# The second layer's first product by seven products of quarters, through DRAM, with the sums on VectorE

## What was changed

The second layer runs in two phases. In the first, the 2304 tokens are three blocks of 768. In each block h = y @ w2_in is split in halves of the tokens (384), of the contracted features and of the hidden features, and for each of eight pairs of hidden blocks the four quarters of the result come from seven products of sums of quarters (Strassen's in Winograd's form). Each product is six matmuls with 384 columns; a pair (the 24 values of `p`) has 42. GpSimd makes the sums ahead of the products, for the tokens once in a block and for the weights once in all; ScalarE and VectorE cut them into parts, with GpSimd making the rest for three of the seven sums of tokens. Behind the products ScalarE copies two of them out of PSUM and VectorE makes the seven additions; then the exponential (ScalarE), the clipping (GpSimd, where VectorE did it before) and the maximum (VectorE) follow for each quarter, and the result goes to DRAM. In the second phase the result is loaded again, tile by tile, cut into parts, and `elu_down` runs alone. The output weights are cut in the third block.

```diff
+    TB = 384
+    NB = TOK // (2 * TB)
+    PAIR = U2 // 2
+    NP = NB * PAIR
+    PRODUCTS = range(7)
+    LO_POOL = 4
...
+            def y_early_sums(b):
+                for q in range(2):
+                    pool.wait_ge(s_ysrc[q], 16 * b + 16)
+                    nc.gpsimd.tensor_tensor(y_fp(b, 2, q), y_src(q, 0, 1), y_src(q, 0, 0), ALU.subtract
+                                            ).then_inc(s_ysum, 1)
+                    nc.gpsimd.tensor_tensor(y_fp(b, 3, q), y_src(q, 1, 1), y_src(q, 0, 1), ALU.subtract
+                                            ).then_inc(s_ysum, 1)
+            def y_t2(b):
+                for q in range(2):
+                    pool.wait_ge(s_ysum, 8 * b + Y_SUM[2][q])
+                    if b == 0:
+                        pool.wait_ge(s_ylo, q + 1)
+                    nc.gpsimd.tensor_tensor(y_fp(b, 1, q), y_src(q, 1, 1), y_tmp(q), ALU.subtract).then_inc(s_ysum, 1)
+            def y_t4(b):
+                for q in range(2):
+                    pool.wait_ge(s_ysum, 8 * b + Y_SUM[1][q])
+                    if b == 0:
+                        pool.wait_ge(s_ylo, 2 * 2 + q + 1)
+                    else:
+                        pool.wait_ge(s_alo, 7 * PAIR)
+                    nc.gpsimd.tensor_tensor(y_fp(b, 5, q), y_src(q, 1, 0), y_fp(b, 1, q), ALU.subtract
+                                            ).then_inc(s_ysum, 1)
+            def y_lo(b, k):
+                for q in range(2):
+                    pool.wait_ge(s_yhi, 14 * b + 2 * k + q + 1)
+                    nc.gpsimd.tensor_tensor(y_op(k, q, 1), y_fp(b, k, q), y_op(k, q, 0).bitcast(F32), ALU.subtract
+                                            ).then_inc(s_yplo, 1)
+            def w_sums(j):
+                need(pool, s_alo, 7 * j)
+                for i in pair_load(j):
+                    pool.wait_ge(s_w[i], 16 * ((C_2 + 2 * j + 1) // 4) + 16)
+                nc.gpsimd.tensor_tensor(w_fp(j, 2), w_src(j, 1, 0), w_src(j, 1, 1), ALU.add).then_inc(s_wsum, 1)
+                nc.gpsimd.tensor_tensor(w_fp(j, 3), w_src(j, 0, 0), w_src(j, 1, 0), ALU.subtract).then_inc(s_wsum, 1)
+                pool.wait_ge(s_wsum, 4 * j + W_SUM[2])
+                nc.gpsimd.tensor_tensor(w_fp(j, 1), w_fp(j, 2), w_src(j, 0, 0), ALU.subtract).then_inc(s_wsum, 1)
+                pool.wait_ge(s_wsum, 4 * j + W_SUM[1])
+                pool.wait_ge(s_alo, 7 * j + 2 + 1)
+                nc.gpsimd.tensor_tensor(w_fp(j, 6), w_src(j, 0, 1), w_fp(j, 1), ALU.subtract).then_inc(s_wsum, 1)
+            def below(p, row, col):
+                e = exp_block(row, col)
+                pool.wait_ge(s_ex, 4 * p + EXP_AT[row, col])
+                nc.gpsimd.tensor_scalar(e, e, 1.0, -1.0, ALU.min, ALU.add).then_inc(s_em, 1)
...
+            for p in range(NP + 1):
+                b, j = divmod(p, PAIR)
+                if p > 0:
+                    below(p - 1, 0, 1)
+                if p == NP:
+                    break
+                if j == 0 and b > 0:
+                    y_lo(b, 5)
+                    y_lo(b, 6)
+                if b == 0 and j in CUT_A2:
+                    w_sums(CUT_A2[j])
+                if b + 1 < NB and j == 4:
+                    y_early_sums(b + 1)
+                if b + 1 < NB and j == 5:
+                    y_t2(b + 1)
+                    y_t4(b + 1)
+                if b == NB - 1:
+                    for c in CUT_OUT.get(j, []):
+                        pool.wait_ge(s_m, 7 * (PAIR * b + (2 * (c - C_OUT) + 1) // 7 + 1))
+                        pool.wait_ge(s_w[c % 4], 16 * (c // 4) + 16)
+                        nc.gpsimd.tensor_scalar(part_slot(c)[:, 0], stage[:, c % 4], 1.0, 1.0, ALU.mult, ALU.mult
+                                                ).then_inc(s_ohi, 1)
+                below(p, 0, 0)
+                if j == PAIR - 1 and b + 1 < NB:
+                    y_lo(b + 1, 4)
+                below(p, 1, 1)
+                below(p, 1, 0)
...
+            def y_hi(b, k):
+                if b > 0:
+                    act.wait_ge(s_m, 7 * (PAIR * b - 1) + k + 1)
+                for q in range(2):
+                    if k in Y_SUM:
+                        act.wait_ge(s_ysum, 8 * b + Y_SUM[k][q])
+                    else:
+                        act.wait_ge(s_ysrc[q], 16 * b + 16)
+                    if b == 0:
+                        if k < 3:
+                            act.wait_ge(s_val, U1)
+                        else:
+                            released(act, 2 * (k - 3) + q)
+                    nc.scalar.copy(y_op(k, q, 0), y_fp(b, k, q)).then_inc(s_yhi, 1)
+            def w_hi(j):
+                for k in PRODUCTS:
+                    if k in W_SUM:
+                        act.wait_ge(s_wsum, 4 * j + W_SUM[k])
+                    else:
+                        for i in pair_load(j):
+                            act.wait_ge(s_w[i], 16 * ((C_2 + 2 * j + 1) // 4) + 16)
+                    released(act, Y_SLOTS + (7 * j + k) // 2)
+                    nc.scalar.copy(w_op(j, k, 0), w_fp(j, k)).then_inc(s_ahi, 1)
+            def exp(p, row, col):
+                need(act, s_elu, 4 * (p - 1) + EXP_AT[row, col])
+                if (row, col) == (1, 1):
+                    act.wait_ge(s_c, 2 * p + 2)
+                else:
+                    act.wait_ge(s_u, 5 * p + {(0, 0): U_11, (1, 0): U_21, (0, 1): U_12}[row, col])
+                src = out_block(p, row, col)
+                nc.scalar.activation(exp_block(row, col), src, ACT.Exp).then_inc(s_ex, 1)
...
+            for p in range(NP + 1):
+                b, j = divmod(p, PAIR)
+                if p > 0:
+                    exp(p - 1, 0, 1)
+                if p == NP:
+                    break
+                act.wait_ge(s_m, 7 * p + 1)
+                need(act, s_gst[p % 2][0], 16 * (p // 2))
+                nc.scalar.copy(out_block(p, 0, 0), ps[:, bank(p, 0), 0:TB]).then_inc(s_v, 1)
+                if j == 0 and b > 0:
+                    y_hi(b, 6)
+                ahead = j == PAIR - 1 and b + 1 < NB
+                if ahead:
+                    y_hi(b + 1, 0)
+                    y_hi(b + 1, 1)
+                act.wait_ge(s_m, 7 * p + 3)
+                need(act, s_gst[p % 2][1], 16 * (p // 2))
+                nc.scalar.copy(out_block(p, 1, 1), ps[:, bank(p, 2), 0:TB]).then_inc(s_v, 1)
+                if p == 0:
+                    take_y(len(ORDER1) - 1)
+                if b == 0 and j in CUT_A2:
+                    w_hi(CUT_A2[j])
+                if ahead:
+                    y_hi(b + 1, 2)
+                    y_hi(b + 1, 3)
+                exp(p, 0, 0)
+                exp(p, 1, 1)
+                if ahead:
+                    y_hi(b + 1, 4)
+                exp(p, 1, 0)
+                if ahead:
+                    y_hi(b + 1, 5)
             for tj in range(len(ORDER2)):
                 w = TILES[ORDER2[tj]][1]
                 for u in range(U2):
                     n = U2 * tj + u
-                    r = n % 2
-                    act.wait_ge(s_h, n + 1)
-                    nc.scalar.activation(sig[:, r, 0:w], ps[:, r, 0:w], ACT.Exp).then_inc(s_e, 1)
-                    act.wait_ge(s_g2, n + 1)
-                    nc.scalar.copy(hid[:, r, 0, 0:w], gval[:, r, 0:w]).then_inc(s_g2hi, 1)
-                    if u == 0:
-                        if tj == 0:
-                            take_y(len(ORDER1) - 1)
-                        else:
-                            take_out(tj - 1)
-                    if X_UNIT <= u < X_UNIT + NK and tj + 1 < len(ORDER2):
-                        cut_x(FIRST2 + tj + 1, u - X_UNIT)
+                    act.wait_ge(s_gld[n % 4], 16 * (n // 4) + 16)
+                    hid_free(act, n)
+                    nc.scalar.copy(hid[:, n % 2, 0, 0:w], xp[:, n % 4 // 2, n % 2, 0:w]).then_inc(s_g2hi, 1)
+                    if u == 0 and tj > 0:
+                        take_out(tj - 1)
...
+            def y_lo(b, k):
+                for q in range(2):
+                    dve.wait_ge(s_yhi, 14 * b + 2 * k + q + 1)
+                    cut_lo(y_op(k, q, 1), y_fp(b, k, q), y_op(k, q, 0)).then_inc(s_ylo, 1)
+            def w_lo(j):
+                for k in PRODUCTS:
+                    dve.wait_ge(s_ahi, 7 * j + k + 1)
+                    cut_lo(w_op(j, k, 1), w_fp(j, k), w_op(j, k, 0)).then_inc(s_alo, 1)
+            def add(p, dst, first, k):
+                dve.wait_ge(s_m, 7 * p + k + 1)
+                nc.vector.tensor_tensor(dst, ps[:, bank(p, k), 0:TB], first, ALU.add).then_inc(s_u, 1)
+            def elu(p, row, col):
+                dve.wait_ge(s_em, 4 * p + EXP_AT[row, col])
+                o = out_block(p, row, col)
+                nc.vector.tensor_tensor(o, o, exp_block(row, col), ALU.max).then_inc(s_elu, 1)
...
+                        if j - 4 in range(LO_POOL):
+                            y_lo(0, j - 4)
+                        if j in CUT_A:
+                            w_lo(CUT_A[j])
+            for p in range(NP + 1):
```

(209 more changed lines are left out.)

198 lines of the change are left out of this document (122 added, 76 removed).

## The program it belongs to

```python
# attention on (4, 8, 576, 64): decay from cumsum(log f), causal softmax, times v
x = attention(q, k, v, f)                # then laid out as (2304, 512)
# first layer: w_gate, w_val (512, 1536), w_out (1536, 512)
y = (sigmoid(x @ w_gate) * (x @ w_val)) @ w_out
# second layer: w2_in (512, 2048), w2_out (2048, 512)
h = y @ w2_in
g = where(h > 0, h, exp(minimum(h, 0)) - 1)
out = g @ w2_out                         # (2304, 512), all float32
```

## Baseline

| | before |
|---|---|
| median of three runs | 1092.0 us (1091.3 to 1092.2) |
| the profiled execution, its span | 1092.45 us, 1090.7 us |
| TensorE matmul busy | 1069.0 us (98%) |
| VectorE busy | 520.6 us (48%) |
| ScalarE busy | 436.0 us (40%) |
| GpSimd busy | 302.2 us (28%) |
| HBM read, written | 78.72 MB, 28.39 MB |
| granted TensorE clock, mean | 0.995 |

### Profiler output for the unedited kernel

How to read it: one execution, slowest core, us unless ns; L and a number is a source line. 1 busy time by engine, 2 the same in 40 slices (tenths; PEclk the granted TensorE clock), 3 DMA queues, 4 the chain that set the end, 5 groups by cost and what they waited for, 6 DMA issues and landing times.

```text
span 1090.7 us, 15390 instructions
## 1 busy us (share of the span) xinstructions
PE 1069.0 (98%) x5666; PEld 916.5 (84%) x5666; DVE 520.6 (48%) x1080; ACT 436.0 (40%) x934; POOL 302.2 (28%) x521
## 2 busy tenths in 40 slices
PE   4999999999999999999999999999999999999998
PEld 4998888888888888888899888888888888888897
DVE  4688777777662553433231344443343333343343
ACT  3777777777773222222221121222222222222232
POOL 2789887877762421000010122100000000000000
PEclk8999999999999999999999999999999999999999
DMA  5677788888753734222130343310100020010010
GB/s 121 163 197 205 189 219 213 210 209 207 208 146 99 232 88 143 70 97 77 49 107 2 96 136 87 97 30 0 50 29 0 1 73 1 1 54 1 1 39 20
DMA packets 124378, 108.11 MB, mean 99 GB/s; under 512 B 64080, under 2 KB 86608, under 8 KB 124304
## 3 DMA queue, kind: packets, MB, share of 16 engines
q1 hardware_dynamic: 123248, 106.88, 35.7%
q10 hardware_dynamic: 1056, 0.26, 0.1%
HBM read 78.72 MB, written 28.39 MB: 98 GB/s over the span
## 4 chain that ended last, share of the span: by engine, by line
PE 92%; DVE 3%; DMA 2%; ACT 1%; issue 1%; POOL 1%; SPq 0%; DVEq 0%; POOLq 0%
PE ps L992 19%; PE ps L994 19%; PE ps L993 18%; PE ps L1111 18%; PE ps L987 5%; PE ps L968 5%; PE ps L952 2%; PE ps L953 2%; PE ps L1005 2%; PE ps L930 2%; DVE pt L756 1%; DMA stage<-in_moe_w_gate_dram 1%; ACT pt L649 1%; DVE wgo L756 1%; PE ps L982 0%
## 5 line engine op out<-in xcount | busy, mean ns | idle before, releaser
L993 PE MATMUL ps<-acts,wgo 128*128 128x512 f32 (+1 forms) x460 | 169.2, 368 | 0.0
L994 PE MATMUL ps<-acts,wgo 128*128 128x512 f32 (+1 forms) x460 | 169.2, 368 | 0.0
L992 PE MATMUL ps<-acts,wgo 128*128 128x512 f32 (+1 forms) x460 | 169.1, 368 | 0.0
L756 DVE TENSOR_TENSOR hid<-gval,hid 128x512 fp32r<-128x512 f32 (+1 forms) x140 | 92.1, 658 | 90.1 <-ACT hid L743 51.5
L992 PE MATMUL ps<-acts,wv 128*128 128x512 f32 (+1 forms) x340 | 131.7, 387 | 0.0
L1111 PE MATMUL ps<-wgo,hid 128*128 128x512 f32 x540 | 130.8, 389 | 0.0
L994 PE MATMUL ps<-acts,wv 128*128 128x512 f32 (+1 forms) x340 | 125.7, 370 | 0.0
L993 PE MATMUL ps<-acts,wv 128*128 128x512 f32 (+1 forms) x340 | 125.4, 369 | 0.0
L741 ACT ACTIVATE sig<-ps 128x512 f32<-128x512 f32 (+1 forms) x80 | 44.4, 555 | 198.6 <-PE ps L994 198.6
L898 DVE TENSOR_SCALAR sig<-sig 128x512 f32<-128x512 f32 (+1 forms) x80 | 32.1, 401 | 186.3 <-ACT sig L741 186.3
L1111 PEld LDWEIGHTS ps<-wgo,hid 128*128 128x128 f32 x540 | 100.7, 188 | 20.5
(11 more groups left out here) (80 smaller groups left out, 1844.9 us busy)
## 6 DMA issues: line engine op xcount, KB each, us to landing
decay<-cum_scratch SPq DMA_DIRECT2D x64, 288.0 KB, 4.7
xp<-x_scratch SPq DMA_DIRECT2D x48, 256.0 KB, 4.1
x_scratch<-xo SPq DMA_DIRECT2D x64, 144.0 KB, 2.9
val_scratch<-gval SPq DMA_DIRECT2D x36, 256.0 KB, 2.7
vbuf<-val_scratch SPq DMA_DIRECT2D x36, 256.0 KB, 2.7
stage<-in_moe_w_out_dram SPq DMA_DIRECT2D x28, 256.0 KB, 4.1
rawv<-in_v_dram SPq DMA_DIRECT2D x32, 128.0 KB, 2.5
y_scratch<-yev SPq DMA_DIRECT2D x4, 1024.0 KB, 5.2
```

The costliest lines, as they stand in the source:

```text
L756: return nc.vector.tensor_tensor(dst, src, hi_part.bitcast(F32), ALU.subtract)
L992: nc.tensor.matmul(o, w(0), x(0), start=start, stop=False)
L993: nc.tensor.matmul(o, w(0), x(1), start=False, stop=False)
L994: return nc.tensor.matmul(o, w(1), x(0), start=False, stop=stop)
```

## Expected

The prediction took VectorE to have no room left beside TensorE, about 7.3 us a pair: 24 x 7.3 + 29 + 4 = 208 us against 199, +9 us less a little for buffering, so 1099 us, between 1079 and 1118.

## Measured

New time over old: 1.0811, so slower.

| | before | after |
|---|---|---|
| median | 1091.65 us (1090.82 to 1092.2) | 1180.33 us (1178.51 to 1181.46) |
| ratio, 95% interval | | 1.0811 (1.0793 to 1.083) |
| profiled execution, its span | 1092.45 us, 1090.7 us | 1179.43 us, 1177.6 us |

The kernel became slower by 88.7 us, the two profiled executions differ by 86.9 us of span. The new first phase runs from 688.6 to 975.6 us of the trace, 287 us with 2.8 us of the first layer's last matmuls in it, where the first product took 199 us before: 85 us more. The second phase takes 198.8 us for the matmuls that the prediction put at 198 us. The loss lies in the first phase.

A forecast was written before the change was run, and what follows sets the result against it.

The forecast's parts named there:

- TensorE would be relieved of 23 us: First product on TensorE: 960 matmuls costing 199 us become 24 x 42 of 384 columns costing 176 us, 23 us less.
- The time would go the other way, because what follows the seven products does not fit beside them: First product: added work, mostly on VectorE, brings it to 208 us against 199, or +9 us, less a little for buffering.
- The clip would take under 0.63 us: Clipping of the exponential, ahead of the first quarter's maximum: under 0.63 us.
- One wait of 0.6 us a pair, at the first maximum: VectorE's first-quarter maximum waits in order for exponential and clipping, one addition filling in: some 0.6 us idle per pair.
- VectorE would be full at 7.1 to 7.4 us a pair: Seven additions and four maxima, 6.5 us, plus idling: VectorE needs 7.1 to 7.4 us where TensorE needs 7.33.
- Other work in the queues would cost 29 us and the border 4 us: Weights, copying out, block changes and output weights in VectorE's queue: about 29 us, some hidden; TensorE idle between phases: about 4.
- 5 us or more was forecast for a change: Each of the two changes of block in the first phase: 5 us or more with its waits on GpSimd.
- The output weights, forecast at 12 us: Output weights in VectorE's queue in the third block: 16 x 0.74 = 12 us.
- The rival: VectorE catches up within pairs, TensorE stays the bound at 176 us, about 12 us of stalls: 1081 us; no chance given.

## Afterwards

### Why the forecast had the direction and not the size

The main cause of the loss is the clip of the exponential, min with 1 and then add -1, that the change moved from VectorE to GpSimd. It takes GpSimd 1.49 us for 128x384, and the four clips of a pair stand one after the other in a ring with the exponential and VectorE's additions: the fifth addition of a pair frees its first exponential, that frees the first clip, and the last clip frees the last maximum, which stands in VectorE's queue ahead of the next pair's additions. With the clips left out the kernel took 1090.4 us in place of 1180.3 us: 89.9 us, as much as the whole loss of 88.7 us.

Part of that came by way of TensorE's clock. In the first phase of the change as it stands 138 matmuls followed the last after some 0.32 us in place of 0.174 us, 20 us in all, at a mean granted clock of 0.90; without clips 24 did, 3.7 us in all, at 0.97. They stand behind TensorE's waits, and most of those went with the clips; what the lower clock costs by itself no run shows.

- *TensorE would be relieved of 23 us.* Right. A matmul of 384 columns follows the last after 0.174 us, forecast 0.175, and a pair needs 7.3 us of them.
- *The time would go the other way, because what follows the seven products does not fit beside them.* Right in direction: forecast 1099 us, measured 1180 us. The direction did not hang on the misread clip, since with an operation of the assumed length in its place the kernel was still slower than before (1120 us); but the reason given, a VectorE that is full in every pair, is not what the runs show.
- *The clip would take under 0.63 us.* This is the step that failed. The figure was read from GpSimd multiplying 448 columns by a scalar, an operation of the same name and of like shape; the kernel before has no minimum on GpSimd whose row could have been read. With two multiplications in the clip's place GpSimd did take 0.57 to 0.65 us, and the kernel 1120.1 us; so 60 us hang on that one reading. (Without any operation there it took another 29.6 us less: so much an operation of 0.6 us still costs there, by its own time and by the sums and weights that stand in GpSimd's queue ahead of it. No run parts the two.) With four kinds of operation side by side, those with a minimum took 1.44 and 1.79 us and those with multiply or add alone 0.51 and 0.54 us. The Trainium skill, in "GPSIMD Engine Reference", section 4.1 (Engine selection), puts an operation of GpSimd with one input at roughly line rate. The two multiplications (0.51 to 0.65 us) agree with that better than the minimum (1.44 us) does; for the minimum the measurement decides.
- *One wait of 0.6 us a pair, at the first maximum.* This failed with it. All four clips lie on the way round: from fifth addition to fifth addition a pair takes 9.80 us, 5.86 us of that in the clips, and VectorE waits for GpSimd 1.76 us at the first maximum and 0.61 us at two more. GpSimd's 43% of busy time and its 3.94 us of idleness in every pair hid that, as a share does when an engine's idle time is spent waiting for the engines that wait for it.
- *VectorE would be full at 7.1 to 7.4 us a pair.* Wrong for a pair, nearer for the phase. Its operations were counted at 0.55 us and 0.04 us between; in fact the next starts 0.47 us after an operation of 0.55 us (725.26, 725.74, 726.21 in the trace after), and without clips a pair's eleven took 5.73 us, 0.19 us of it waiting, so VectorE has room in a pair. Over the whole first phase without clips it was busy for 182.1 of 198.9 us, so there is little room for other work. Only when the clip was put back on VectorE was it full, busy for 94.5 of 100 us, and the kernel took 1124.7 us: 34 us more than without clips, for 96 clips at some 0.36 us each.
- *Other work in the queues would cost 29 us and the border 4 us.* Too small. With two multiplications in the clip's place, as short as was assumed, the kernel still took 1120 us, 21 us over the forecast. There a pair alone took 7.28 us, but the five pairs up to and through a change of block took 47.15 us, 10.7 us over five alone, where 5 us or more was forecast for a change; and the border of the phases kept TensorE idle for 9.3 us (13.2 us in the change as it was), because cutting the first block of the second phase stands in VectorE's queue behind the last pair's four maxima. The output weights, forecast at 12 us, came out near it: the six pairs beside their cutting took 56.5 us, 12.8 us over six alone.
- *The rival: VectorE catches up, TensorE stays the bound, 12 us of stalls, 1081 us.* Nearer to what is left when the clip is out of the way: 176 us of matmuls, 15.2 us of waits and some 3.5 us more for matmuls at half the clock, 1090 us. So most of the 23 us are given back at the changes of block and the border even with no clip, and the seven products gain 1.2 us there. That part was read from the trace of the run without clips; no run took the changes of block away.

VectorE is also held up by GpSimd directly, beside the clips and at the changes of block. A maximum of two operands in SBUF takes it 0.56 us alone and 0.85 us beside a clip, while the additions that take one operand from PSUM stay at 0.55 us. The Trainium skill names this contention in "GPSIMD Engine Reference", section 8 (Key points): the two engines share interfaces to SBUF, and VectorE's instructions with two SBUF inputs contend. The trace agrees, 0.56 against 0.85 us.

### What to carry to other kernels

Before an operation is moved to another engine, find that very operation, with its ALU function and not only its name and shape, in a trace of that engine; where there is none, the estimate is open, here by a factor of 2.4 (1.49 us for 0.63 us). Then follow one unit of the loop round all the engines until it comes back to the same instruction: the durations on that way, not an engine's busy share, are the least time of the loop. And when the price of a faster product is work on engines that were idle, add up what else stands in their queues at the changes of block, for most of the gain of 23 us was gone there before the clip was counted.

### What the runs showed of the hardware

- GpSimd's tensor_scalar on 128x384 in float32: 0.51 us for multiply and add, 0.51 to 0.65 us for two multiplications, 1.44 us for a minimum alone, 1.49 us for minimum and add in a run of its own kind, 1.79 us for the same right behind a minimum alone. Why the last differs is open.
- VectorE's tensor_tensor with two operands in SBUF: 0.56 us alone, 0.85 us beside GpSimd's clip, 1.34 us beside GpSimd's subtraction of two tensors; with one operand in PSUM 0.55 us throughout.
- In the run without clips TensorE's matmuls of 384 columns followed each other after 0.32 us behind a wait of 3.78 us (granted clock 0.50 from 761 to 765 us, the level of 1.2 GHz) and then after 0.174 us again (0.99 from 765 to 771 us, the level of 2.4 GHz); behind a wait of 1.29 us shortly before they kept 0.174 us but for the first.
